# Linear attention ahead of two expert layers: the order of mask, scaling, bonus sum and logits on VectorE within an attention tile

## The edit

In each attention tile VectorE takes the mask of tile i+1 ahead of the scaling of tile i+2, and the logits of tile i-1 ahead of the bonus sum of tile i+3. The instructions and their data are the same; only VectorE's order changes.

```diff
@@ -1111,16 +1111,16 @@
 
             def tile(b, c, i):
                 static = isinstance(i, int)
+                if not (static and i + 1 >= NT):
+                    mask(i + 1, c + 1)
                 if not (static and i + 2 >= NT):
                     scale_rkT(b + (c + 2) // CB, (c + 2) % CB, i + 2)
-                if not (static and i + 1 >= NT):
-                    mask(i + 1, c + 1)
                 if c < CB - 1:
                     update_state(b, c, i)
+                if not (static and i < 1):
+                    take_logits(i - 1)
                 if not (static and i + 3 >= NT):
                     sum_bonus(i + 3, c + 3)
-                if not (static and i < 1):
-                    take_logits(i - 1)
                 if static and i == START_AT + 1:
                     start_expert()
                 if static and i == START_AT - 2:
```

## The program it belongs to

```python
B, H, S, D = 4, 8, 768, 48          # 3072 tokens, 384 wide
for t in range(S):
    kt, vt, rt = (k[:, :, t], v[:, :, t], r[:, :, t])
    cur = np.einsum('bhd,bhe->bhde', u[None] * kt, vt)
    y[:, :, t] = np.einsum('bhd,bhde->bhe', rt, state + cur)
    state = w[None, :, :, None] * state + np.einsum('bhd,bhe->bhde', kt, vt)
# x: y as rows of tokens
logits = x @ w_gate + modality_bias[modality_id]
e_idx = np.argmax(logits, axis=1)
# gate = softmax(logits) at e_idx
out[e_idx == e] = gate * (np.maximum(x @ w1[e], 0) @ w2[e])
# then: maximum of three products, times w_out
```

## Baseline

| | before |
|---|---|
| median of 3 runs | 702.7 us (702.43 to 707.68) |
| profiled execution, own time | 702.92 us |
| its span | 701.1 us |
| TensorE busy over the span | 666.6 us, 95% |
| VectorE, ScalarE, GpSimd busy over the span | 41%, 36%, 38% |
| VectorE busy between 40 and 80 us | 36.94 of 40 us |
| TensorE busy between 40 and 80 us | 36.24 of 40 us |

### One profiled run, no edit

The page is one execution under the profiler, slowest core; times in us unless marked ns, Lnnn a source line. Parts: engine busy times, 40 slices in busy tenths (PEclk is TensorE's granted clock), DMA queues, the critical chain, the costliest instruction groups (busy, mean ns, idle before and its releaser), DMA issues.

```text
span 701.1 us, 14746 instructions
## 1 busy us (share of the span) xinstructions
PE 666.6 (95%) x4620; PEld 574.4 (82%) x4621; DVE 288.0 (41%) x572; ACT 255.2 (36%) x570; POOL 268.7 (38%) x368
## 2 busy tenths in 40 slices
PE   2989998998999999999999999999999999999998
PEld 1868777467899998899999888988988988888887
DVE  8999899686433324433322232022022122131120
ACT  7768885533533334532323222121221221221221
POOL 6888981214322222233432063332342332332320
PEclk9999999999999999999999999999999999999999
DMA  8998898345522223522211000100100110110101
GB/s 220 260 250 225 234 277 312 107 121 199 163 67 67 64 60 90 191 67 81 69 50 44 25 24 23 46 22 23 46 23 23 45 34 11 45 34 19 38 0 46
DMA packets 28615, 65.66 MB, mean 94 GB/s; under 512 B 5297, under 2 KB 17330, under 8 KB 28562
## 3 DMA queue, kind: packets, MB, share of 16 engines
q1 hardware_dynamic: 16944, 40.56, 20.0%
q0 software_dynamic: 5568, 14.58, 7.2%
q10 hardware_dynamic: 6050, 9.86, 4.3%
HBM read 48.44 MB, written 16.55 MB: 93 GB/s over the span
## 4 chain that ended last, share of the span: by engine, by line
PE 80%; DVE 6%; issue 3%; ACT 2%; DMA 1%; POOL 0%; DVEq 0%; ACTq 0%; POOLq 0%
PE ps L1584 70%; PE ps L1608 3%; DVE aT L1063 1%; ACT aT L774 1%; PE ps L1479 1%; PE ps L1575 1%; PE ps L1627 1%; PE ps L1509 1%; PE ps L1697 1%; PE ps L1519 1%; DMA xg<-x_rows,idx_i 1%; DVE ob L1298 0%; DVE bonus L1055 0%; DVE state L1078 0%; PE ps L1504 0%
## 5 line engine op out<-in xcount | busy, mean ns | idle before, releaser
L1441 DVE TENSOR_TENSOR max<-ps,max 128x512 f32<-128x512 f32 x36 | 24.9, 691 | 175.2 <-PE ps L1584 172.4
L725 POOL TENSOR_TENSOR h2l<-max,h2h 128x512 fp32r<-128x512 f32 x36 | 46.4, 1291 | 98.9 <-ACT h2h L980 98.8
L774 ACT ACTIVATE aT<-ident,bonus 128x128 f32<-128x128 f32 x192 | 58.8, 389 | 24.3 <-DVE bonus L1055 24.2
L885 ACT ACTIVATE hTh<-ps 128x512 fp32r<-128x512 f32 x48 | 26.1, 596 | 111.3 <-PE ps L1608 56.9
L1584 PE MATMUL ps<-y0h,minw_hi 128*128 128x512 f32 x162 | 65.1, 402 | 0.0
L1584 PE MATMUL ps<-w2h,hTh 128*128 x192 | 64.7, 337 | 0.0
L1584 PE MATMUL ps<-w2h,hTl 128*128 x192 | 64.5, 336 | 0.0
L1584 PE MATMUL ps<-w2l,hTh 128*128 x192 | 64.3, 335 | 0.0
L1584 PE MATMUL ps<-y0h,minw_lo 128*128 128x512 f32 x162 | 64.2, 396 | 0.0
L1584 PE MATMUL ps<-y1h,minw_hi 128*128 128x512 f32 x162 | 63.9, 394 | 0.0
L1584 PE MATMUL ps<-y0l,minw_hi 128*128 128x512 f32 x162 | 63.3, 391 | 0.0
(11 more groups left out here) (267 smaller groups left out, 1397.0 us busy)
## 6 DMA issues: line engine op xcount, KB each, us to landing
rkv_sb<-in_rkv SPq DMA_DIRECT2D x24, 576.0 KB, 5.4
rkT<-in_rk_turned SPq DMA_DIRECT2D x48, 192.0 KB, 5.3
y_rows<-y_sb ACTq DMA_DIRECT2D x25, 192.5 KB, 3.5
stage<-in_w SPq DMA_DIRECT2D x9, 512.0 KB, 5.5
x_rows<-x_sb SPq DMA_DIRECT2D x18, 192.0 KB, 4.0
m_raw<-in_m_in ACTq DMA_DIRECT2D x9, 384.0 KB, 3.5
stage<-in_w SPq DMA_DIRECT2D x4, 576.0 KB, 3.9
y_rows<-masks SPq DMA_DIRECT2D x10, 192.5 KB, 4.5
```

Source lines behind the costliest of these rows:

```text
L725: pool.tensor_tensor(h2l[:, f, :], max2[:, f % 2, :], h2h[:, f, :].bitcast(F32), ALU.subtract).then_inc(h2lo, 1)
L774: last = act.activation(aT[:, c % 3, n, a * P:(a + 1) * P], ident[:, :], ACT.Copy, scale=bonus[:, c % 2, h:h + 1])
L885: act.activation(hTh[:, 4 * n:4 * n + 4, :].rearrange("p c t -> p (c t)"), ps[:, HTB + n, :], ACT.Copy).then_inc(hhi, 1)
L1441: dve.tensor_tensor(max1[:, f % 2, :], ps[:, MB + 3 * (f % 2) + 1, :], max0[:, f % 2, :], ALU.max).then_inc(m1_done, 1)
```

## A guess before measuring

Attention's tile step, set by a loop across four engines with TensorE and VectorE nearly full, was taken as 4.6 us, 0.35 more than now; over some 18 tiles that adds 6.3 us, giving 709.0 us, range 703.5 to 713.5.

## Timing with the edit

Slower: a run takes 1.1% more time than it did.

| | before | after |
|---|---|---|
| median of 20 runs | 704.86 us (702.0 to 709.5) | 713.86 us (707.42 to 722.28) |
| ratio, disturbed executions left out | | 1.0108 (1.0087 to 1.0129) |
| eleven steps from the 10th to the 21st score group | 54.43 to 100.29 us, 4.17 us each | 57.34 to 108.50 us, 4.65 us each |
| last score group of attention | 117.09 us | 125.46 us |
| end of the span | 701.1 us | 711.6 us |

The change makes the kernel 1.1% slower, 7.6 us by the ratio. A score group is the sixteen score matmuls of one tile, and the time from one to the next is the step of a tile. The times along the trace are those of a second profiled execution of the changed kernel (713.36 us, its span 711.6 us). The first one fell into a disturbed state; it took 720.16 us, and its step over the same eleven tiles is 4.65 us too.

The account below looks back on a forecast made before the run.

Parts of the forecast that it names:

- this loop: Attention: bonus sum, diagonals, x copy, turning, logits, then the next tile's bonus sum; 4.49 us a trip, one tile each.
- four links: Attention loop: bonus start to diagonal start 0.58 us, to x copy 2.35, to turning 0.61, to logits 0.87.
- the fifth: Attention loop, from the logits to the next VectorE instruction: some 0.08 us.
- The sum of 6.3 us: Attention: 4.6 us a tile, 0.35 more than now, over some 18 tiles.
- the long tile: Attention: one tile with extra routing work on VectorE, among the 17 score groups in 72 us, 4.24 us a tile.
- the mask swap: VectorE in attention: mask ahead of scaling gains nothing, as the later of the two releases the scores in either order.
- The second limit: VectorE in attention: scores 1.16, two masks 1.47, scaling 1.54, then state and logits, together about 4.6 us a tile.
- The way to the other side: VectorE's scaling falls from 1.54 to 1.22 us, 0.3 us for sixteen tiles, near 698 us; faster by over 1%: 0.05.
- the stages behind: After attention: a TensorE chain that starts when attention ends, so the delay passes through.

## Afterwards

### Why the prediction was right, and where its sums were off

The main cause: with the logits ahead of the bonus sum, a loop closes that moves on by one tile each trip. The bonus sum of tile i+2 releases the eight diagonals that ScalarE writes into the score tile, behind them stands the copy of x, for which TensorE's turned rows wait, behind these stand the gate logits, for which VectorE's logits wait, and behind those now stands the bonus sum of tile i+3. A trip measures 4.60 us, and the tiles of attention come every 4.65 us in place of 4.17. With the logits swap alone they come every 4.65 us too, and with the logits swap and the loop cut, by ScalarE's copy of x ahead of the diagonals, every 4.08 us.

- The prediction named this loop and gave it 4.49 us a trip from the trace of before. It measures 4.60: four links agree within 0.01 us, and the fifth, from the logits to the bonus sum, takes 0.17 us where 0.08 was assumed. Of the loop's terms it alone was mis-sized.
- The sum of 6.3 us was 0.35 us a tile over 18 tiles. The step grew by 0.48 us, because it was 4.65 us for the 4.6 assumed, and 4.17 before for an assumed 4.24, which had the long tile in its mean. So eleven steps alone brought 5.3 us; the last score group came 8.4 us later in an execution without a slow start, and the ratio of 1.0108 (1.0087 to 1.0129) makes 7.6 us of the whole.
- The prediction's 709.0 us stood against a before of 702.7, from which the ratio gives 710.3 us, inside its range of 703.5 to 713.5. The twenty runs of the kernel before have a median of 704.86, and the median after, 713.86, lies just above that range. It held a change within 1% to be a little likelier (0.53) than a loss of more (0.42); the measured 1.08% lies at that border.
- The two halves apart: logits ahead of the bonus sum costs 1.15% (0.8 to 1.51) by itself, mask ahead of the scaling 0.38% (0.11 to 0.64). The two add up to more than the whole. With ScalarE's x copy and logit parts moved ahead of the diagonals, which cuts the loop, the first half shows no cost beside the kernel before (ratio 0.9989, 0.9952 to 1.0027), and the whole change 0.19% (-0.16 to 0.54). Beside the kernel before with the same order on ScalarE, whose step is 3.95 us, a small cost is left: 4.08 us with the first half, 4.15 us with both.
- The prediction said of the mask swap that it gains nothing, since the scores need both mask and scaling in either order. It gains nothing, but the time at which it left the swap was not nothing, and this term was missing from the sum: 0.38% with that swap alone, its step 4.27 us. The scaling used to fill VectorE's wait for the scores, and without it VectorE idled 8.6 us ahead of the mask between 36 and 112 us, for none before. That this is what the 0.38% consist of is argued, not shown; a lower clock, told below, may have a part in it.
- The second limit was wrong. The prediction added scores, masks, scaling, state and logits in series and called 4.6 us a tile VectorE's own limit too. With the same order on VectorE and the loop cut on ScalarE the step was 4.15 us: state, logits and bonus sum run beside the scores. The 4.6 us a tile of the sum is the figure of this limit and not the loop's 4.49, with which the sum would have been some 4.3 us. That 4.6 lies so close to the measured 4.65 is luck.
- The way to the other side, a scaling that gets cheaper where GpSimd is idle and so ends attention earlier, came half true. The scaling did get cheaper, from a mean of 1540 ns to 1292 ns, and VectorE's busy time over the run fell from 288.0 to 284.5 us, but the loop had no slack to give it to the end. Its place behind the mask is not the whole reason: with the logits swap alone, where it stays ahead of the mask, its mean was 1281 ns, and GpSimd's products for the bonus sum took 1662 ns in place of 1465.
- That the stages behind pass the delay through holds in the main: from the last score group to the end it is 584.0 us before and 586.1 us after. The 2.1 us more cannot be put down to the change: with the logits swap and the loop cut, where nothing was lost, it is 586.1 us too.

What stays open is how the loss beyond the eleven steps divides. With the mask ahead of the scaling, by itself or in the second profile of the whole change, the tenth score group came 2.9 us later than before, behind a spell of low granted clock between 50 and 60 us (means of 0.76 to 0.90 over 5 us); with the logits swap alone it came 0.9 us later, and no such spell shows. With the loop cut on ScalarE it is the same: the spell stands there with the mask ahead (0.84 and 0.82), and not without it. So the swap of the mask seems to bring the spell on; what makes the clock fall there was not tried.

### What to carry to other kernels

When instructions of one engine are put in another order, follow each of them through the other engines until the path comes back to that engine, and count by how many tiles it has moved on: the length of the trip over that number is a floor for the step, whatever the busy shares say: here 4.60 us a trip and 4.65 us a step, with TensorE and VectorE busy 84% and 81% of that stretch. A wait that cost nothing in the old order can set the step once the instruction behind it feeds the start of the path. Cutting one link was enough here, on an engine that the change did not touch. Work that waits for nobody may be filling a wait where it stands: moving such a scaling behind the one that has to wait went with a loss of 0.38%.

### What the runs showed of the hardware

Where VectorE's scaling and a product of GpSimd meet in these rows, the one that starts later takes longer. In the kernel after, a product and a scaling that do not overlap:

```profile
68.03 1.01 POOL L570 TENSOR_TENSOR xg<-rk,u_sb 128x384 f32<-128x384 f32 x1 [0.85 <-DVE bonus L1055]
...
69.09 1.20 DVE L1049 TENSOR_TENSOR rkT<-rkT,gT 112x1024 f32<-112x1024 f32 x1
```

In the run with the logits swap and the loop cut, the same two with an overlap, and a product of GpSimd ahead of them:

```profile
67.45 1.01 POOL L567 TENSOR_TENSOR rk<-rkv_sb 128x384 f32<-128x384 f32 x1
67.75 1.79 DVE L1049 TENSOR_TENSOR rkT<-rkT,gT 112x1024 f32<-112x1024 f32 x1
...
68.62 1.79 POOL L570 TENSOR_TENSOR xg<-rk,u_sb 128x384 f32<-128x384 f32 x1 [0.16 <-POOL rk L567]
```

The scaling starts 0.71 us ahead of the end of the first product and takes 0.59 us more than alone; the second product starts 0.92 us ahead of the scaling's end and takes 0.78 us more. The first product, which the scaling overlaps, still takes 1.01 us. The Trainium skill, "SBUF — State Buffer", section "Who interferes with whom", states that VectorE and GpSimd contend for one pair of ports, which one holds as an exclusive lock. The rows agree with a wait for the other's end better than with two that share a rate.

TensorE's level at a given point differs between executions. The first four matmuls of the first expert, which start after a wait for gathered rows, took 1.96 us in the kernel before, 1.98 us with the mask swap alone and 3.54 us with the logits swap alone, whose granted clock between 135 and 140 us was 0.71. The loss is not explained by a lower mean clock: executions at the same mean granted clock differ by 5.4 us at 0.995 (two of the kernel after at 708.7 us at the mean, six of the kernel before at 703.3), by 9.1 us at 0.993 (three and nine) and by 8.4 us at 0.990 (four and eight). And in the first 22 us the column of the granted clock reads 1.00 while sixteen score matmuls take 2.08 us for 1.16 later. In the run with the logits swap and the loop cut such a group took 2.00 us at 104.51 us, where the column reads 0.50 between 105 and 107 us, the level of 1.2 GHz. So the duration at the start is that of the lower level, and the column does not show it.
